# Moving the turn of a chunk's keys behind its rows, and the state's products one turn later, in a three-stage kernel

## The diff under test

The key turn moves from the turn before the rows to the place right behind them, in the same turn as `attend`. The state's products leave `attend` (its last argument becomes `None` in the laced part) and stand behind `turn_x`, one turn later. ScalarE's and VectorE's shares of both (`turned_k`, `low_k`, `state`, and `decayed_state` for the next chunk) move one or two of their turns later, and the wait in front of overwriting the values' high part is set one chunk later. The start-up, which calls `attend` with a state tile, keeps its order. No instruction is added or removed on a data path.

```diff
--- before.py
+++ after.py
@@ -751,7 +751,7 @@
                 act.wait_ge(v_in[c], 16 * (2 * b + half + 1))
                 act.activation(v_sb[:, c, :], v_sb[:, c, :], ACT.Copy, scale=VS).then_inc(v_scaled, 1)
                 if not (isinstance(m, int) and m < NC):
-                    act.wait_ge(y_ready, UP + m - 2)
+                    act.wait_ge(y_ready, UP + m - 1)
                 act.wait_ge(v_scaled, m + 1)
                 act.activation(vh[:, c, :], v_sb[:, c, :], ACT.Copy).then_inc(vh_done, 1)
 
@@ -948,14 +948,14 @@
                                 att_high(nb, nh, c, 1, b_y)
                             if start and f == 4:
                                 late_cols_copy()
-                            if f % 4 == 0 and f > 0 and update(nh, c):
+                            if f % 4 == 1 and f > 3 and update(nh, c):
                                 turned_k(nb, nh, c, b_s)
                             if f == 2 and nh == 1:
                                 decayed_state(nb, nh, 0)
                             if f % 4 == 2 and f > 3:
                                 turned_x(nb, nh, c, b_y)
-                                if c + 1 < NC and update(nh, c + 1):
-                                    decayed_state(nb, nh, c + 1)
+                            if f in (8, 12) and update(nh, f // 4 - 1):
+                                decayed_state(nb, nh, f // 4 - 1)
                             if start and f == 6:
                                 gate_cols_high(1, late_cols)
                             if f == 3:
@@ -1356,16 +1356,16 @@
                         if f % 4 == 0 and f > 0:
                             if not start:
                                 att_low(nb, nh, c, 1, b_y)
-                            if update(nh, c):
-                                low_k(nb, nh, c, b_s)
                         if f % 4 == 1 and f > 3:
                             y_rows(nb, nh, c, b_y)
                             if update(nh, c):
-                                state(nb, nh, c, b_s)
+                                low_k(nb, nh, c, b_s)
                         if start and f == 6:
                             gate_cols_low(1, late_cols)
                         if f % 4 == 2 and f > 3:
                             low_x(nb, nh, c, b_y)
+                            if update(nh, c):
+                                state(nb, nh, c, b_s)
                         if not start and f == 10:
                             place_rows(g - 1)
                         if f in (5, 10):
@@ -1717,7 +1717,7 @@
                 n, earlier_chunks = 6 * b + 3 * half + c, half + c > 0
                 pe.wait_ge(att_l_done, 2 * n + 2)
                 pe.wait_ge(vl_done, n + 1)
-                if update(half, c):
+                if state_tile is not None and update(half, c):
                     state_add(b, half, c, state_tile)
                 if earlier_chunks:
                     pe.wait_ge(st_done, 5 * b + NC * half + c)
@@ -1810,11 +1810,10 @@
                                 if start and f == 1:
                                     pe.wait_ge(g_done, UP + 3)
                                     late_gate_cols()
-                                if f % 4 == 1 and update(nh, c):
-                                    pe.wait_ge(att_l_done, 2 * n + 1)
-                                    turn_k(nb, nh, c, b_s)
                                 if f % 4 == 2:
-                                    attend(nb, nh, c, b_y, b_s)
+                                    attend(nb, nh, c, b_y, None)
+                                    if update(nh, c):
+                                        turn_k(nb, nh, c, b_s)
                                 if f % 4 == 3:
                                     if c == 1 and not start:
                                         pe.wait_ge(y_evac, UP + n + 1)
@@ -1823,6 +1822,8 @@
                                         pe.wait_ge(y_evac, UP + n + 1)
                                         turn_late_cols()
                                     turn_x(nb, nh, c, b_y)
+                                    if update(nh, c):
+                                        state_add(nb, nh, c, b_s)
                         elif f == 4:
                             rank(g - 1)
                         elif f in (13, 15):
```

## What the kernel has to compute

```python
# attention: batch 4, 8 heads, 768 steps, head size 48
for t in range(S):
    cur = np.einsum('bhd,bhe->bhde', u[None] * kt, vt)
    y[:, :, t] = np.einsum('bhd,bhde->bhe', rt, state + cur)
    state = wt[:, :, :, None] * state + np.einsum('bhd,bhe->bhde', kt, vt)
# x = y as 3072 tokens x 384, then a hidden layer of 2048 units
h = x @ w_in
x = (np.maximum(h, 0.0) + alpha * np.minimum(h, 0.0)) @ w_out
# then one of 8 experts (384 -> 1024 -> 384) for each token, the one with the largest logit
logits = x @ w_gate
expert_idx = np.argmax(logits, axis=1)
...
out[mask] = gate_w[mask, None] * (np.maximum(xe @ w1[e], 0.0) @ w2[e])
```

## Where the time went without the edit

| | |
|---|---|
| time, median of 3 runs | 759.95 us (759.77 to 761.17) |
| profiled execution | 760.99 us, span 758.9 us |
| TensorE busy (matmuls) | 726.3 us, 96% |
| VectorE busy | 429.6 us, 57% |
| ScalarE busy | 393.1 us, 52% |
| GpSimd busy | 405.0 us, 53% |
| granted TensorE clock, mean | 0.991 of full |
| HBM traffic | 224 GB/s over the span |

### Profiler output for the unedited kernel

The page is one execution under the profiler, slowest core; times in us unless marked ns, Lnnn a source line. Parts: engine busy times, 40 slices in busy tenths (PEclk is TensorE's granted clock), DMA queues, the critical chain, the costliest instruction groups (busy, mean ns, idle before and its releaser), DMA issues.

```text
span 758.9 us, 17816 instructions
## 1 busy us (share of the span) xinstructions
PE 726.3 (96%) x6751; PEld 508.7 (67%) x6751; DVE 429.6 (57%) x930; ACT 393.1 (52%) x825; POOL 405.0 (53%) x403
## 2 busy tenths in 40 slices
PE   4799999999999999999999999998999999999996
PEld 3446656666666666666666676566788788788784
DVE  8689757766676686666776654636333233333331
ACT  3685677767767767767857764542122122122210
POOL 7546597788779779779778776352111111111111
PEclk9999999999999999999999999999999999999999
DMA  8926656555557563672761447983799767766773
GB/s 320 412 108 204 200 196 217 181 184 179 189 182 263 185 214 117 213 250 89 246 223 71 167 153 251 371 310 131 244 413 415 289 210 223 265 234 224 249 252 120
DMA packets 42695, 170.09 MB, mean 224 GB/s; under 512 B 5198, under 2 KB 13136, under 8 KB 37104
## 3 DMA queue, kind: packets, MB, share of 16 engines
q1 hardware_dynamic: 30160, 108.18, 40.9%
q10 hardware_dynamic: 8928, 50.55, 19.2%
q0 software_dynamic: 3520, 10.17, 3.4%
HBM read 132.34 MB, written 37.33 MB: 224 GB/s over the span
## 4 chain that ended last, share of the span: by engine, by line
PE 63%; POOL 12%; DVE 8%; issue 7%; ACT 5%; DMA 4%; SPq 0%; ACTq 0%; POOLq 0%; DVEq 0%
PE bank L1918 5%; PE bank L1920 5%; PE bank L1919 5%; PE bank L1773 5%; PE bank L1884 5%; PE bank L1885 5%; PE bank L1886 5%; PE bank L1775 5%; PE bank L1774 5%; PE bank L1764 4%; PE bank L1761 4%; PE bank L1762 4%; POOL act_buf L622 3%; POOL arena L616 3%; DVE arena L1087 2%
## 5 line engine op out<-in xcount | busy, mean ns | idle before, releaser
L622 POOL TENSOR_TENSOR act_buf<-act_buf 128x384 f16<-128x384 f32 x128 | 119.4, 933 | 115.6 <-ACT act_buf L840 114.9
L1331 DVE SCALAR_TENSOR_TENSOR act_buf<-neg,slope,bank 128x384 f32<-128x384 f32 x128 | 77.9, 610 | 104.3 <-ACT neg L833 104.0
L715 POOL DMA_INDIRECT out_dram<-neg,dest x28 | 27.6, 986 | 201.4 <-DVE neg L1581 201.4
L1773 PE MATMUL bank<-arena,act_buf 128*128 128x392 f16 x384 | 126.5, 329 | 0.1
L1761 PE MATMUL bank<-xh,arena 128*128 128x384 f16 x384 | 125.5, 328 | 0.9 <-DVE arena L1077 0.9
L1775 PE MATMUL bank<-arena,act_buf 128*128 128x392 f16 x384 | 126.3, 329 | 0.0
L1774 PE MATMUL bank<-arena,act_buf 128*128 128x392 f16 x384 | 126.3, 329 | 0.0
L1762 PE MATMUL bank<-xl,arena 128*128 128x384 f16 x384 | 125.5, 328 | 0.0
L1884 PE MATMUL bank<-shared,arena 128*128 128x128 f16 x672 | 114.1, 219 | 1.7 <-DVE shared L1507 1.7
L833 ACT ACTIVATE neg<-bank 128x384 f32<-128x384 f32 x128 | 62.3, 487 | 101.9 <-PE bank L1764 100.9
L1886 PE MATMUL bank<-shared,arena 128*128 128x128 f16 x672 | 114.1, 219 | 0.0
(11 more groups left out here) (190 smaller groups left out, 1549.1 us busy)
## 6 DMA issues: line engine op xcount, KB each, us to landing
arena<-expert_split ACTq DMA_DIRECT2D x28, 1536.0 KB, 7.6
arena<-w_exp_dram SPq DMA_DIRECT2D x32, 768.0 KB, 5.9
expert_split<-arena SPq DMA_DIRECT2D x32, 768.0 KB, 4.2
arena<-expert_split SPq DMA_DIRECT2D x9, 1536.0 KB, 9.9
arena<-rk_in_dram SPq DMA_DIRECT2D x24, 512.0 KB, 6.9
arena<-rk_tok_dram SPq DMA_DIRECT2D x24, 384.0 KB, 4.4
arena<-w_dram SPq DMA_DIRECT2D x24, 256.0 KB, 5.9
shared<-route_rows ACTq DMA_DIRECT2D x31, 197.0 KB, 2.5
```

The costliest lines, as they stand in the source:

```text
L622: pool.tensor_tensor(gl[:, f % 4, :], gf[:, f % 4, :], gh[:, f % 4, :], ALU.subtract).then_inc(gl_done, 1)
L1773: pe.matmul(at, gh[:, f % 4, ts], woh[:, f, :], start=(f == 0), stop=False)
```

## Measured

Change in run time: +0.28%.

The change made the kernel 0.28% slower: 762.65 us as the median of 20 runs (760.53 to 764.65) against 760.37 us for 20 runs of the kernel before (759.17 to 762.05), a ratio of 1.0028 with a 95% interval of 1.0019 to 1.0036. The forecast was 756.7 us. The profiled execution of the changed kernel took 764.04 us, 1.4 us over its median.

A forecast was written before the change was run, and what follows sets the result against it. TensorE was taken to bound the stage: of 3.7 us of waits about 0.5 stays and 0.3 at the key turn goes, about 3.3 us off 759.95, so 756.7 us, range 755.4 to 759.2.

The forecast's parts named there:

- what moves has room: Moved key turn, 0.59 us ScalarE plus 0.68 us VectorE, under two microseconds, is covered by TensorE's three microseconds of matmuls.
- the timeline of one chunk at 150 us: Keys' split ended 154.63 us; TensorE, free at 154.09 us, started the state's products at 154.78 us.
- The premise that TensorE bounds the stage: In the changed stage, TensorE stands still for only about 6 us between 60 and 470 us.
- The 3.7 us of waits for the keys: TensorE's waits before the state's products, five places, longest 1.2 us, for VectorE's low part; about 3.3 us gain in all.
- the 0.3 at the key turn: TensorE's wait of 0.3 us in front of the key turn, claimed to go.
- about 0.5 us for the rows' wait: What the scores' own low part would still hold back, about 0.5 us in the longest place.
- The strongest other way: ScalarE and VectorE fall behind, next scores wait about 0.3 us in 17 chunks, 762 us; slower had chance 0.06.

## Looking back

### Why the prediction was wrong

The forecast was 756.7 us and faster; the kernel took 762.65 us, 0.28% longer than before.

**Main cause.** In the first half sequence behind the start-up, and only there, ScalarE's high part of the turned keys came to stand directly behind the next chunk's decayed keys, which wait 3.43 us for GpSimd. VectorE, whose queue is full in that stretch because the weights' splits run there too, stood still 2.93 us in front of the keys' low part, and everything behind it came late: the mask of the next scores stood 4.93 us behind hidden tile 7 instead of 1.54, and hidden tile 8 followed tile 7 by 9.16 us instead of 5.77. Exchanging just these two ScalarE operations took the kernel from 1.0028 to 0.9992 of the time of the kernel before (759.22 us against 759.83) and that step to 7.11 us. Giving the first half its old order, with the later halves in the new one, gave 758.0 us and 5.76 us. The 1.2 us by which the weights' splits became longer went together with the standing still; no run separates the two.

**The step that failed: "what moves has room".** The prediction set the key turn, 0.59 us on ScalarE and 0.68 us on VectorE, against over three microseconds of matmuls, by the timeline of one chunk at 150 us. It counted what the operations last, and not what stands ahead of them. A moved operation waits for all that stands ahead of it in its new place: the keys' high part started at 64.91 us, right behind the decayed keys and 3.6 us after the keys were turned. The page "TensorE: Matmul & The Clock Gate" of the Trainium skill, in its section on the array's architectural detail, says of ScalarE and VectorE that their queues are strictly first in, first out; the trace agrees, with the 3.6 us that the turned keys stood ready. The premise that TensorE bounds the stage failed at the same place: from the start of the mask to tile 8 it takes 4.22 or 4.23 us, in the kernel before, in the changed one and in the two with one operation put first, and ScalarE works through without a gap once the mask is there, so VectorE's lateness passes on whole. And the chunk taken as the pattern came from a later half: in those the decayed keys stand elsewhere, so nothing in that timeline could show the loss. There the prediction's room was real: VectorE of the changed kernel stands 6.6 us in 12 places for the keys' high part after 105 us, at most 0.6 us in one, and loses nothing by it. The first half's ScalarE order was in the code, and its full VectorE in the windows (4.9 of 5 us busy from 65 to 75 us in the kernel before).

**The gain was mis-sized too.** The 3.7 us of waits for the keys were taken as one sum to be won, 3.3 us of it to be seen in the time (its own terms, 3.7 less 0.5 and the 0.3 at the key turn, make 3.5). Of the 3.7 us, 1.7 lie in the first half, where the new order loses more than that. In the later halves 2.1 us of key waits and 0.3 us at the key turn go, and the rows' wait for the scores' low part grows from 0.9 to 2.2 us, in five places instead of two: TensorE comes to the same low part a little earlier and stands there instead. That leaves 1.1 us, and the hidden tiles show 1.1 us: with only the later halves in the new order they are 2.61 us ahead of the kernel before at the second half's start and 3.70 us at the eighth's. The prediction left about 0.5 us for the rows' wait, in one place.

**The strongest other way came near the time by luck.** It put 762 us on ScalarE and VectorE falling behind everywhere, so that the scores wait 0.3 us in each of 17 chunks; slower had a chance of 0.06. ScalarE did stand for the key turn, 11.8 us in 12 places after 105 us, but no scores waited there. The loss was one chunk's lateness of over 3 us, of which the later halves won back about 1 us.

**The two waits of the scores, 2.1 us for the state and 1.9 us for GpSimd, are signs and not the cause.** With the state made earlier, 2 us ahead of the scores, these waited 2.15 us for the next thing in VectorE's queue, and the kernel took 761.99 us. The wait for GpSimd 18 us later comes out of a chain that is already 3 us behind: the decayed queries start 18.62 us after tile 7 instead of 15.23, the same 3.39 us by which tile 8 is late.

**The sums agree, in part by luck.** 3.4 us lost in one step, less 1.1 us won later, is 2.3 us, and the medians differ by 2.28 us. Elsewhere the same sum is off by 0.9 to 1.5 us: with the two ScalarE operations exchanged it gives 0.2 us of loss, and 0.6 us of gain was measured; with the first half alone in the new order it gives 3.4 us, and 4.86 was measured. The profiled execution lost 1.6 us more in its first half: from tile 8 to the second half it took 30.46 us, and 28.8 in the five other traces, since TensorE ran 3.3 us at half clock there, behind its wait for GpSimd. What such falls of the clock add to the median is not known.

### What to carry to other kernels

When an operation moves in an engine's program, look at what will stand ahead of it in that program and what that waits for, in every stage that has an order of its own; here the first half had one, and durations said nothing of it. A wait in front of a bounded engine names the last link that came late: ask whether the engine that it names was itself standing still, and where, before moving that link. A wait taken away is worth only the distance to the next condition in line: here 1.1 us of 2.4 in the later halves.

### What the runs showed of the hardware

VectorE's splits of the weights and GpSimd's instructions held each other up here. GpSimd's timeline of the changed kernel, around the two stretched splits of VectorE (66.58 to 68.87 us and 71.91 to 74.31 us):

```profile
66.34 0.91 POOL L622 TENSOR_TENSOR act_buf<-act_buf 128x384 f16<-128x384 f32 x1 [1.80 <-ACT act_buf L840]
67.22 2.69 POOL L571 TENSOR_TENSOR shared<-arena 128x512 f32<-128x512 f32 x1
...
71.78 0.91 POOL L601 TENSOR_TENSOR arena<-arena 128x384 f16<-128x384 f32 x1
72.66 2.51 POOL L578 TENSOR_TENSOR arena<-arena 128x384 f32<-128x384 f32 x1
```

Each split that starts while a GpSimd instruction runs is longer by about what that one still has to go (0.54 us, with 0.67 us to go; 0.65 us, with 0.78 us to go), and each GpSimd instruction that starts under a split is 1.5 us longer than the 1.17 and 1.00 us that it took in the kernel before. The page "SBUF — State Buffer" of the Trainium skill, in its section on the two separate sides, describes this as an exclusive lock on a shared pair of ports, held for a whole instruction; these four lengths agree with it. So a shift in time alone made these two splits 1.2 us longer, with no work added.

The granted clock of TensorE, by windows of the changed kernel (length, busy us of TensorE's matmuls and weight loads, VectorE, ScalarE and GpSimd, then the clock):

```profile
85.00:90.00 5.00, 3.14 (x22) 1.72 (x20) 2.44 (x5) 3.89 (x9) 3.74 (x4) 1.00 0.00 0
90.00:95.00 5.00, 5.00 (x31) 2.83 (x32) 4.18 (x7) 2.40 (x4) 1.56 (x2) 0.66 0.68 221
```

After TensorE had stood 1.9 us up to 89.9 us, the clock was at half, 1.2 GHz, from about 90.8 to 94.1 us, which cost 1.65 us by an estimate, half of that time. The same kernel's wait of 2.1 us up to 72 us, and one of 2.15 us with the first chunk's state made earlier, were followed by no such fall. With only the first half in the new order the same wait of 2.1 us up to 72 us was followed by one, from about 73.3 to 76.7 us:

```profile
70.00:75.00 5.00, 2.98 (x23) 1.95 (x24) 4.92 (x10) 0.88 (x2) 2.92 (x3) 0.83 1.03 267
75.00:80.00 5.00, 5.00 (x27) 2.77 (x26) 4.90 (x7) 4.27 (x8) 0.20 (x1) 0.83 1.07 309
```

Tile 8 came no later there, 9.16 us behind tile 7 as without the fall. Waits of about 2 us thus had a second price that came in some executions and not in others, at the same place.
